# Woven passage: eight lower weight blocks on GpSimd, the last mixed copy ahead of greater, and TensorE's wait for it behind six second products

**Profile.** How to read it: one execution, slowest core, us unless ns; L and a number is a source line. 1 busy time by engine, 2 the same in 40 slices (tenths; PEclk the granted TensorE clock), 3 DMA queues, 4 the chain that set the end, 5 groups by cost and what they waited for, 6 DMA issues and landing times.

```text
span 513.2 us, 11653 instructions
## 1 busy us (share of the span) xinstructions
PE 494.2 (96%) x4073; PEld 435.2 (85%) x4073; DVE 362.1 (71%) x1047; ACT 215.1 (42%) x578; POOL 214.6 (42%) x296
## 2 busy tenths in 40 slices
PE   5999998989999999999999999999999999999995
PEld 4677776879898999989999889998899998999993
DVE  4899999784652588844888448886468873588842
ACT  5899898645542422234222243223322233422222
POOL 5887888621332233334333343333433322433333
PEclk9999999999999999999999999999999999999998
DMA  8787887238000300031000210002010002100021
GB/s 277 229 279 262 277 280 238 85 118 333 3 0 1 123 1 1 1 61 63 0 0 0 61 39 22 0 0 58 4 61 0 0 0 61 61 2 1 1 63 65
DMA packets 22285, 40.18 MB, mean 78 GB/s; under 512 B 3024, under 2 KB 4432, under 8 KB 22240
## 3 DMA queue, kind: packets, MB, share of 16 engines
q1 hardware_dynamic: 21728, 39.51, 24.0%
q0 software_dynamic: 512, 0.08, 0.1%
HBM read 30.85 MB, written 8.74 MB: 77 GB/s over the span
## 4 chain that ended last, share of the span: by engine, by line
PE 87%; DVE 4%; POOL 3%; SPq 2%; issue 2%; DMA 1%; ACT 0%; DVEq 0%
PE bank L1075 13%; PE bank L1077 13%; PE bank L1180 13%; PE bank L1181 13%; PE bank L1179 13%; PE bank L1076 13%; PE both L1134 4%; PE bank L1108 3%; PE bank L1096 2%; POOL probs L449 2%; DMA bias_edge<-in_base 1%; DVE wout_l L726 1%; DVE probsT L765 1%; DVE xt_all L771 0%; SPq L308 0%
## 5 line engine op out<-in xcount | busy, mean ns | idle before, releaser
L488 POOL TENSOR_TENSOR g_hl<-g_tmp,g_hl 128x384 fp32r<-128x384 f32 x96 | 119.8, 1247 | 268.4 <-ACT g_hl L630 254.3
L624 ACT ACTIVATE g_tmp<-g_tmp 128x384 f32<-128x384 f32 x96 | 50.3, 524 | 211.1 <-DVE g_tmp L890 211.1
L1075 PE MATMUL bank<-xt_h,win_h 128*128 128x384 f32 x384 | 130.1, 339 | 0.3 <-DVE win_l L726 0.3
L1077 PE MATMUL bank<-xt_h,win_l 128*128 128x384 f32 x384 | 129.5, 337 | 0.0
L1076 PE MATMUL bank<-xt_l,win_h 128*128 128x384 f32 x384 | 128.9, 336 | 0.0
L1179 PE MATMUL bank<-wout_h,g_hl 128*128 128x512 f32 x288 | 112.6, 391 | 1.7 <-DVE xt_all L771 1.7
L1181 PE MATMUL bank<-wout_h,g_hl 128*128 128x512 f32 x288 | 113.6, 395 | 0.0
L1180 PE MATMUL bank<-wout_l,g_hl 128*128 128x512 f32 x288 | 113.5, 394 | 0.0
L890 DVE TENSOR_SCALAR g_tmp<-bank 128x384 f32<-128x384 f32 x96 | 53.0, 552 | 68.7 <-PE bank L1077 64.5
L801 DVE CUSTOM_DVE_ANT_0 both<-x_rows_sb,gates 128x512 f32<-128x512 f32 x90 | 96.7, 1117 | 0.0
L895 DVE TENSOR_TENSOR g_tmp<-bank,g_tmp 128x384 f32<-128x384 f32 x96 | 53.6, 558 | 51.4 <-ACT g_tmp L624 51.3
(11 more groups left out here) (76 smaller groups left out, 506.4 us busy)
## 6 DMA issues: line engine op xcount, KB each, us to landing
shifted_v<-in_v SPq DMA_DIRECT2D x19, 256.0 KB, 3.3
v_sb<-in_v SPq DMA_DIRECT2D x18, 256.0 KB, 4.1
q_sb<-in_q SPq DMA_DIRECT2D x17, 256.0 KB, 4.0
k_sb<-in_k SPq DMA_DIRECT2D x17, 256.0 KB, 4.7
x_rows<-x_rows_sb SPq DMA_DIRECT2D x5, 769.5 KB, 5.8
out<-x_rows_sb SPq DMA_DIRECT2D x5, 768.0 KB, 3.6
gates<-in_gs_rows SPq DMA_DIRECT2D x3, 768.0 KB, 13.2
win_raw<-in_w_in SPq DMA_DIRECT2D x8, 256.0 KB, 5.0
```

What stands on the lines that cost most here:

```text
L488: nc.gpsimd.tensor_tensor(g_hl[:, f % 4, 1, :], g_tmp[:, f % 2, :], g_hl[:, f % 4, 0, :].bitcast(F32), ALU.subtract).then_inc(s["g_lo"], 1)
L1075: pe.matmul(dst, ah, bh, start=(i == 0), stop=False)
L1077: last = pe.matmul(dst, al, bh, start=False, stop=end)
```

**Old kernel.**

- median of three runs: 516.26 us
- profiled execution, its own time: 514.85 us
- its span in the trace: 513.2 us
- TensorE busy: 494.2 us (96%)
- VectorE busy: 362.1 us (71%)
- ScalarE busy: 215.1 us (42%)
- GpSimd busy: 214.6 us (42%)
- granted TensorE clock, mean: 0.996

**Computes.**

```python
scores = scale * np.matmul(q, k.transpose(0, 1, 3, 2))        # 4 x 8 heads, 576 x 64
mask = (rel >= 0) & (rel < 128)
scores = np.where(mask, scores + bias[None], -1000000000.0)
attn = np.exp(scores - np.max(scores, axis=-1, keepdims=True))
attn = attn / (np.sum(attn, axis=-1, keepdims=True) + 1e-09)
x = np.matmul(attn, v)                                        # reshaped to 2304 x 512
...
h = x @ w_in                                                  # 512 x 2048
g = np.where(h >= 1, h, np.where(h <= -1, 0.0, (h + 1) ** 2 / 4.0))
x = g @ w_out                                                 # 2048 x 512
...
do_compute = x @ w_skip > 0      # experts only for such tokens
...
h = np.maximum(xc[mask] @ w1[e], 0.0)
y[mask] = gate_w[mask, None] * (h @ w2[e])
```

**Modification.** GpSimd makes the lower halves of blocks 4 to 11, two after each of its first four lower halves of g, and VectorE none of them. VectorE's greater of step 3 stands behind its last mixed copy instead of ahead of it. TensorE waits for that copy behind the six second products instead of ahead of them. The waits of TensorE for weight blocks follow the new owners: blocks up to the twelfth are counted by GpSimd's semaphore.

```diff
--- before.py
+++ after.py
@@ -287,6 +287,7 @@
         WOVEN = {f: range(4 + 2 * f, 6 + 2 * f) for f in range(BEGUN)}
         DENSE_STEP = {f: range(3 * f, min(3 * f + 3, 32)) for f in range(BEGUN, 11)}
         EARLY_BLOCKS = len(EARLY) // 2
+        POOL_BLOCKS = EARLY_BLOCKS + 2 * BEGUN
         FIRST_SPLIT = NG - 5
 
         def split_place(i, which):
@@ -456,7 +457,10 @@
 
                 raw, hi, lo = (w[:, b % 4, :] for w in weights(*SPLITS[b // 4]))
                 if lower:
-                    pool.wait_ge(s["w_hi_early"], b + 1)
+                    if b < EARLY_BLOCKS:
+                        pool.wait_ge(s["w_hi_early"], b + 1)
+                    else:
+                        pool.wait_ge(s["w_hi"], b + 1 - EARLY_BLOCKS)
                     nc.gpsimd.tensor_tensor(lo, raw, hi.bitcast(F32), ALU.subtract).then_inc(s["w_lo_early"], 1)
                 else:
                     if b == 0:
@@ -499,6 +503,8 @@
 
             for f in range(NF):
                 g_lower(0, f)
+                for b in WOVEN.get(f, ()):
+                    early_split(b, True)
             with pool.Fori(1, NCH) as c:
                 for f in range(NF):
                     g_lower(c, f)
@@ -930,12 +936,9 @@
                 clip(0, f)
                 if f < T_BACK:
                     turned_out(NG - T_BACK + f)
-                greater(0, f)
+                    greater(0, f)
                 mixed_out(NG - PV_BACK + f)
-                for b in WOVEN[f - 1] if f else ():
-                    w_lower(b)
-            for b in WOVEN[BEGUN - 1]:
-                w_lower(b)
+            greater(0, BEGUN - 1)
             dve.wait_ge(s["rest_in"], 32)
             dense(0, None, True, BEGUN)
             with dve.Fori(1, NCH - 1) as c:
@@ -1149,10 +1152,10 @@
 
             def weights_split(n):
 
-                if n <= EARLY_BLOCKS:
+                if n <= POOL_BLOCKS:
                     pe.wait_ge(s["w_lo_early"], n)
                 else:
-                    pe.wait_ge(s["w_lo"], n - EARLY_BLOCKS)
+                    pe.wait_ge(s["w_lo"], n - POOL_BLOCKS)
 
             def first_product(c, f):
                 if f == 0:
@@ -1245,12 +1248,12 @@
                     turn(NG - T_BACK + f)
                 mix(NG - PV_BACK + f)
 
-            pe.wait_ge(s["xt_copied"], NG)
             pe.wait_ge(s["rest_in"], 32)
             pe.wait_ge(s["const_done"], 1)
             for f in range(BEGUN - LAG):
                 for j in range(TPC):
                     second_product(0, f, j)
+            pe.wait_ge(s["xt_copied"], NG)
             dense(0, None, BEGUN)
             whole_steps(0)
             with pe.Fori(1, NCH - 1) as c:
```

**Outcome.** New time over old: 0.9957, so close to no change.

The changed kernel took 513.77 us, the median of six runs (513.54 to 514.34), against 515.89 us for six of the kernel before (515.44 to 516.39). The ratio is 0.9957, with a 95% interval of 0.9945 to 0.9969: 2.1 us faster, with an interval of about 1.6 to 2.8 us. The forecast was 515.7 us in a range of 514.9 to 516.5.

The account below looks back on a forecast made before the run. TensorE, 96% busy, was taken to bound the kernel. Second products end 1.65 us earlier, some 1.1 us is given back waiting for GpSimd's last block, net about 0.5 us: 515.7 us, range 514.9 to 516.5.

Parts of the forecast that it names:

- The passage: First product of step 0 to that of step 4: 1.65 us gained, some 1.1 given back, net about 0.5 us.
- GpSimd's price: In the passage, one lower half of a weight block costs GpSimd 1.28 us, so it keeps up until the last step.
- the forecast's way to slower: GpSimd's blocks stretch to 1.7 us each, last done near 117.5 us, kernel about 518.5 us; slower by over 0.2%: chance 0.07.
- the start of step 4 is all that counts: After the passage TensorE paces every engine; only step 4's first product matters, starting about 114.75 instead of 115.25 us.

**Why the prediction missed its range.**

The change gave the lower halves of eight weight blocks to GpSimd, put VectorE's last mixed copy ahead of greater, and let TensorE run six second products before it waits for that copy. The forecast was 515.7 us, 0.5 us less than before; 513.77 us were measured against 515.89.

- **The passage went as forecast.** The forecast had TensorE's second products start at once behind the last mix, GpSimd finish the last of the eight lower halves a microsecond after TensorE wanted them, and a net gain of about 0.5 us. The trace has them finish and TensorE idle 0.96 us for them; the passage took 19.83 us instead of 20.41, a gain of 0.58. The change removed a wait of 1.66 us ahead of the second products and put one of 0.96 us behind them. That the net gain came out within 0.1 us was no luck: with the trace's later start of step 0 (0.96 us) taken off, the last lower half was done at 114.57 us where 114.6 was forecast, and step 4 started at 114.67 where 114.75 was.

- **GpSimd's price was right.** One block of 128 x 512 was put at 1.28 us; in the passage its eight blocks took 1.29 us each, so they did not stretch to 1.7 us, the forecast's way to slower. VectorE takes 0.68 us for one, a ratio of 1.9, though three of its eight in the passage before took 1.51 us, each with 0.96 us of one lower half of g on GpSimd beside it. The Trainium skill, "GPSIMD Engine Reference", section "3. Performance versus the Vector engine", has GpSimd 1.96 times slower on a two-input operation of 2048 elements; this case's trace agrees at 512. With the lower halves left on VectorE and only the two moves on order made, the passage took 19.15 us and the kernel 514.63 us, so the move to GpSimd gave away 0.68 us there.

- **The step that failed: that the start of step 4 is all that counts.** The forecast said that behind the passage every engine is paced by TensorE, and put the kernel's last four microseconds at no change without looking at them. Its rule holds up to TensorE's last second product, which starts 391.2 us behind the first product of step 4 in all eight traces, and not behind it: there GpSimd comes last. **The main cause of the measured gain is 1.05 us at the end**, from 4.14 to 3.09 us between VectorE's write of the flag (whether any token needs an expert) and the end. Before the change an 8 KB fetch of instructions at 508.83 us stood ahead of one packet of GpSimd's last list write, a small DMA with the experts' tokens; the write landed 3.7 us after its issue instead of 2.6, and GpSimd, which waits for it, started its last steps a microsecond after the other engines. With eight instructions less on VectorE no fetch started between 500.3 and 511.5 us.

- **What shows it.** With the old passage and only 16 small instructions added at VectorE's idle start, the end took 3.09 us and the kernel 514.97 us against 516.33 (ratio 0.9974, 0.9959 to 0.9988). With the changed passage and eight such instructions added, so that VectorE's stream had its old length, the end took 4.13 us, with the fetch back beside the list write. In eight traces the end was 3.09 us in the five that had no fetch there and 4.08 to 4.14 us in the three that had one. In each of these three the late packet started within 0.01 us of the end of the fetch (509.19, 509.48 and 511.38 us), and fifteen of the write's sixteen semaphore raises landed at the usual 2.6 us and only the last at 3.7. The measured times are coarser: the 1.05 us are read from traces, and of the times only the padded kernel before, with nothing else changed, tells it from nothing by itself.

- **The sum.** 0.58 + 1.05 = 1.63 us by the traces. The first measurement gave 2.1 us (1.6 to 2.8 by its interval); the same kernel timed again gave 0.65 us (0.2 us slower to 1.8 us faster), and its median, 515.23 us, lies inside the forecast's range. So how far the forecast missed is in part chance. Of the 1.93 us between 515.7 and 513.77 us, 0.37 is that it counted from 516.26 us, where the six runs of before gave 515.89; 0.08 is the passage and 1.05 the end; some 0.4 us stay unexplained. Neither measurement contradicts 1.6 us, and no third stretch was found. Single executions spread by more than that: when the changed kernel was timed again, twelve runs lay between 513.14 and 517.64 us, and over the eight traces the passage began anywhere from 94.84 to 97.63 us (95.80 and 95.39 us in the two of the changed kernel). One trace of each kernel cannot tell whether an edit has a part in that stretch ahead of the passage.

- **Two rules beside these rows.** The Trainium skill, "Runtime: NRT & Kernel Launch", section "Instruction fetch mechanics", says that an engine's sequencer drives a DMA queue of its own to fetch the next piece while it executes, and that crossing to it is "mostly hidden". This case's trace agrees for VectorE itself, which ended its write of the flag 2.63 to 2.64 us behind the start of TensorE's last second product in all eight traces, with the fetch there or not; it was another engine's DMA that paid, and the end took 1.05 us longer. The Trainium skill, "DMA: Bandwidth & Descriptors", section "Queues, rings and completion order", has each DMA engine turn from one queue to another only at packet boundaries, which agrees with a list packet that starts at 509.19 us, when the fetch from 508.83 is over.

- **What stays open.** That packet started 0.53 us behind the one before it, but the landing came 1.1 us late. Where the other half went no view here shows. That the fetch caused the wait is read from the packet's start at its end, in three traces of three, and from its coming and going with the length of VectorE's stream; the fetch alone was never taken away. Nor was it tried which piece of VectorE's code is fetched. And 3.7 us is no sign of a fetch by itself: the third list write of four earlier chunks took 4.0 to 4.2 us to land in every trace, all sixteen raises alike and with no fetch beside it.

**What to carry to other kernels.**

Follow the chain of waits to the very last instruction, not to the last matmul: behind it may stand a DMA that only one engine waits for. A change in the number of instructions of one engine can move code fetches, as it did here, and a fetch beside a small DMA that the end waits for can cost more than the change was meant to bring (1.05 us against 0.5); so time and trace a kernel with a few idle instructions added, as a control, before a microsecond is put down to an edit. And when work moves to a slower engine to free a wait, ask first what the reordering alone gives: here it gave 1.26 us in the passage, and with the move 0.58, so the move to GpSimd was a loss of 0.68 us there.

**What the runs showed of the hardware that was not expected.**

A single 8 KB instruction fetch of 0.3 to 0.5 us delayed the landing of a DMA of another engine by about 1.1 us, in three traces of three in which both were under way together (landing after 3.7 us instead of 2.6); one of the DMA's sixteen semaphore raises was late and fifteen were not. Sixteen memsets of two columns each, in an engine that was idle, made the kernel faster: 1.4 us by the medians (0.6 to 2.1 by the interval), 1.05 us by the end stretch of the trace, with the passage unchanged.

A VectorE subtraction of 128 x 512 took 1.51 us instead of 0.68 in three of the eight blocks of the passage before, each time with 0.96 us of a GpSimd operation of 128 x 384 beside it; the other five took 0.68 us, three of them with 0.29 us of one beside them and two with none.
